# Three batches' ranks between the last keys and scores, two units' logits added from the banks, gates made while the first rows are gathered

## The diff under test

The ranks of the first three batches are multiplied out on TensorE between the last unit's key transposes and its scores, into another bank, and VectorE works on them in the step before, ahead of the last masks. The logits of the last two units, not of the last alone, are added by VectorE straight from the banks, and ScalarE no longer copies them. The one-hots of nine tiles of rows, not six, are made between those two units' additions, and nine, not twelve, at the end. ScalarE takes the square roots right after the last sum of squares, loads the exponential's table after the router's scalings, and takes the exponential ahead of the first expert tile; VectorE makes the gate operations ahead of the first tile's low part and ahead of the first tile. The loads of the feed-forward weights are issued after tile 3, not after tile 0.

```diff
@@ -88,6 +88,7 @@
     lgp_at = cur[0]
     lgp = sb("lgp", [P, NT, H, E])
     gate = sb("gate", [P, NT])
+    root = sb("root", [P, NT])
     row_t = sb("row_t", [P, MT + 1], i32)
     tok_t = sb("tok_t", [P, NT, 2], i32)
     gs = sb("gs", [P, NT])
@@ -178,7 +179,7 @@
     assert cur[0] <= lgp_at + NT * H * E * 4
     cur[0] = lgp_at
     sh = sb("sh", [P, NT, E])
-    rv = {n: sb("v_" + n, [P, NT]) for n in ("s0", "r", "sqr", "s", "sc", "sum")}
+    rv = {n: sb("v_" + n, [P, NT]) for n in ("r", "sqr", "s", "sc", "sum")}
     assert cur[0] <= early_end
     cur[0] = router_top
     assert cur[0] <= top
@@ -698,13 +699,13 @@
             if j == 0 and b >= 2:
 
                 act.wait_ge(x_out, CR + 16 * (b - 1))
-            last_unit = u == NU - 1
+            direct = u - (NU - 2)
             for hd in range(2):
                 act.wait_ge(pe_X, CR + 2 * u + hd + 1)
-                got = bank[(4 if last_unit else 6) + hd][:, 0:CH * (D + E)].rearrange("p (c n) -> p c n", c=CH)
+                got = bank[(4 if direct == 1 else 6) + hd][:, 0:CH * (D + E)].rearrange("p (c n) -> p c n", c=CH)
                 at = HD * j + D * hd
-                if last_unit:
-                    act.wait_ge(r_add, hd + 1)
+                if direct >= 0:
+                    act.wait_ge(r_add, 2 * direct + hd + 1)
                 else:
                     a.copy(lgp[:, CH * b:CH * b + CH, 2 * j + hd, :], got[:, :, D:D + E])
                 a.copy(xc[b % 2][:, :, at:at + D], got[:, :, 0:D]).then_inc(act_X, 1)
@@ -800,6 +801,7 @@
 
 
         act.wait_ge(act_ss, CR + NT)
+        a.activation(root[:], ss[:], ACT.Sqrt).then_inc(r_sqrt, 1)
         for i, ts in enumerate((slice(0, NE_T), slice(NE_T, NT))):
             act.wait_ge(r_high, i + 1)
             a.activation(hightok[:, ts, 0, :], high1h[:, ts, :], ACT.Copy, scale=lane[:, 0:1]).then_inc(r_lane, 1)
@@ -842,21 +844,22 @@
             if not first:
                 y_store(i - 1, 1 - par)
 
+        act.wait_ge(r_lane, 2)
+        a.activation(es[:, 6:7], ident[0:E, 0:1], ACT.Exp)
         x_high(0, 0)
+        act.wait_ge(r_sh, 1)
+        a.activation(sh[:], sh[:], ACT.Exp).then_inc(r_ex, 1)
         tile(0, 0, first=True)
 
+        tile(1, 1)
+
+        act.wait_ge(r_gate, 1)
+        act.dma_start(gd.rearrange("(p t) o -> p (t o)", p=P), gate[:]).then_inc(gate_out, 16)
+        tile(2, 0)
+        tile(3, 1)
         act.wait_ge(x_out, CR + 16 * B)
         for n, src in enumerate((m1, m2, m3, mo)):
             act.dma_start((*stg, stg_o)[n][:], kd(src)).then_inc(m_in[n], 16)
-        tile(1, 1)
-
-        a.activation(rv["s0"][:], ss[:], ACT.Sqrt).then_inc(r_sqrt, 1)
-        tile(2, 0)
-        act.wait_ge(r_sh, 1)
-        a.activation(sh[:], sh[:], ACT.Exp).then_inc(r_ex, 1)
-        tile(3, 1)
-        act.wait_ge(r_gate, 1)
-        act.dma_start(gd.rearrange("(p t) o -> p (t o)", p=P), gate[:]).then_inc(gate_out, 16)
         with act.Fori(2, GT // 2) as g:
             tile(2 * g, 0)
             tile(2 * g + 1, 1)
@@ -1030,7 +1033,7 @@
         def rank_early(lk, ranked):
 
             dve.wait_ge(ranked, 1)
-            got = bank[0][:, 0:E * NE_T].rearrange("p (e t) -> p e t", e=E)
+            got = bank[2][:, 0:E * NE_T].rearrange("p (e t) -> p e t", e=E)
             lk(d.tensor_tensor(pm18[:, 0:E, :], got, hg[:, 0:E, :], ALU.mult))
             lk(d.tensor_reduce(rank18[:], t_e(pm18[:, 0:E, :]), AX.X, ALU.add))
             lk(d.tensor_copy(rank_i[:], rank18[:]))
@@ -1038,10 +1041,9 @@
                d.tensor_scalar(rhi_i[:], rank_i[:], 7, None, ALU.logical_shift_right))
             lk(d.tensor_copy(lowf[:, 0:NE_T], low_i[:]), d.tensor_copy(hg[:, E, :], rhi_i[:]))
 
-        def low_onehot(b):
-            for c in range(CH):
-                t = CH * b + c
-                d.tensor_scalar(low1[b][:, c, :], iot_b[:], lowf[:, t:t + 1], None, ALU.is_equal).then_inc(r_1h, 1)
+        def low_onehot(t):
+            d.tensor_scalar(low1[t // CH][:, t % CH, :], iot_b[:], lowf[:, t:t + 1], None, ALU.is_equal
+                            ).then_inc(r_1h, 1)
 
         def step(u):
             j = u % UPB
@@ -1061,6 +1063,8 @@
                 scans(u + 3, (j + 3) % UPB)
             if u + 1 < NU:
                 scale_q(u + 1, (j + 1) % UPB)
+            if u == NU - 2:
+                rank_early(link, r_rank)
             if u + 2 < NU:
                 recip(u + 2, (j + 2) % UPB)
                 scale_k(u + 2, (j + 2) % UPB)
@@ -1087,11 +1091,10 @@
         dve.wait_ge(act_kT, 2 * NU)
         d.tensor_scalar(stepwise[:], bank[5][:, HC * P:HC * P + 1], 2.0 * NU * P - 0.5, None, ALU.is_lt
                         ).then_inc(fl_set, 1)
-        rank_early(link, r_rank)
 
         with if_stepwise(dve):
 
-            dve.sem_inc(r_add, 2)
+            dve.sem_inc(r_add, 4)
             dve.wait_ge(act_ss, CR + NT)
             dve.wait_ge(x_out, CR + 16 * B)
             dve.wait_ge(act_UA, CR + 5 * NU)
@@ -1118,28 +1121,32 @@
             dve.wait_ge(s_lg, 1)
             choose_early(slow_link, s_run)
             rank_early(slow_link, s_rank)
-            low_onehot(0)
+            for t in range(9):
+                low_onehot(t)
         with dve.Else():
             last6 = slice(NE_T, NT)
-            dve.wait_ge(act_X, CR + 2 * (NU - 1))
-            d.tensor_reduce(lg[:, last6, :], lgp[:, last6, 0:H - 2, :].rearrange("p t j e -> p t e j"),
+            dve.wait_ge(act_X, CR + 2 * (NU - 2))
+            d.tensor_reduce(lg[:, last6, :], lgp[:, last6, 0:H - 4, :].rearrange("p t j e -> p t e j"),
                             AX.X, ALU.add).then_inc(s_lg, 1)
             dve.wait_ge(s_lg, 1)
-            low_onehot(0)
-            for hd in range(2):
-                dve.wait_ge(pe_X, CR + 2 * (NU - 1) + hd + 1)
-                part = bank[4 + hd][:, 0:CH * (D + E)].rearrange("p (c n) -> p c n", c=CH)[:, :, D:D + E]
+            for n, (u, hd) in enumerate(((NU - 2, 0), (NU - 2, 1), (NU - 1, 0), (NU - 1, 1))):
+                if n == 2:
+                    for t in range(9):
+                        low_onehot(t)
+                dve.wait_ge(pe_X, CR + 2 * u + hd + 1)
+                part = bank[(6, 4)[n // 2] + hd][:, 0:CH * (D + E)].rearrange("p (c n) -> p c n", c=CH)[:, :, D:D + E]
                 d.tensor_tensor(lg[:, last6, :], lg[:, last6, :], part, ALU.add).then_inc(r_add, 1)
-                dve.wait_ge(r_add, hd + 1)
-
-
-        dve.wait_ge(r_add, 2)
+                dve.wait_ge(r_add, n + 1)
+
+
+        dve.wait_ge(r_add, 4)
         d.tensor_copy(h7[:, 0:E, 0:1], run18[:, :, NE_T - 1:NE_T])
         d.memset(beg9[:, E:E + 1], 1.0)
         choose(link, slice(NE_T, NT), cand6, h7[:, 0:E, 1:CH + 1])
         d.tensor_tensor_scan(run7[:].rearrange("p e t -> p (e t)"), seg7[:],
                              h7[:, 0:E, :].rearrange("p e t -> p (e t)"), 0.0, ALU.mult, ALU.add).then_inc(r_run, 1)
-        low_onehot(1)
+        for t in range(9, 15):
+            low_onehot(t)
 
         dve.wait_ge(r_rank, 2)
         got = bank[1][:, 0:E * (CH + 1)].rearrange("p (e t) -> p e t", e=E)
@@ -1168,8 +1175,8 @@
         for i, ts in enumerate(parts):
             dve.wait_ge(r_high, i + 1)
             d.tensor_tensor(hightok[:, ts, 1, :], high1h[:, ts, :], slots(tileno, ts), ALU.mult).then_inc(r_tile, 1)
-        low_onehot(2)
-        low_onehot(3)
+        for t in range(15, NT):
+            low_onehot(t)
         link(d.tensor_copy(seven(rw["cnt"][:]), got[:, :, CH:CH + 1]))
 
         dve.wait_ge(r_ss, 1)
@@ -1202,6 +1209,11 @@
         d.tensor_scalar(other_t[:], tsum[:, 1, :], -1.0, 1.0, ALU.mult, ALU.add)
         d.tensor_scalar(nth_t[:], tsum[:, 0, :], 1.0, None, ALU.add)
         d.tensor_copy(first_t[:], tsum[:, 2, :])
+        link(d.tensor_tensor(sh[:], lg[:], over(mx24[:], NT), ALU.subtract))
+        dve.wait_ge(r_sqrt, 1)
+        exact_norm(root[:], ss[:], rv["s"][:], rv["r"][:], rv["sqr"][:])
+        link(d.reciprocal(rv["sc"][:], rv["s"][:]))
+        d.tensor_tensor(sh[:], sh[:], over(rv["sc"][:], NT), ALU.mult).then_inc(r_sh, 1)
         x_low(0, 0)
 
         link(d.scalar_tensor_tensor(rw["step"][:], rw["nt"][:], float(P), rw["cnt"][:], ALU.mult, ALU.subtract))
@@ -1256,20 +1268,13 @@
                 split_high(i - 1, 1)
             h_low(i)
 
-        tile(0, 0, first=True)
-        tile(1, 1)
-        link(d.tensor_tensor(sh[:], lg[:], over(mx24[:], NT), ALU.subtract))
-        dve.wait_ge(r_sqrt, 1)
-        exact_norm(rv["s0"][:], ss[:], rv["s"][:], rv["r"][:], rv["sqr"][:])
-        link(d.reciprocal(rv["sc"][:], rv["s"][:]))
-        d.tensor_tensor(sh[:], sh[:], over(rv["sc"][:], NT), ALU.mult).then_inc(r_sh, 1)
-        tile(2, 0)
         dve.wait_ge(r_ex, 1)
         link(d.tensor_reduce(rv["sum"][:], sh[:], AX.X, ALU.add))
         link(d.tensor_scalar(rv["sum"][:], rv["sum"][:], 1e-9, None, ALU.add))
         d.reciprocal(gate[:], rv["sum"][:]).then_inc(r_gate, 1)
-        tile(3, 1)
```

(11 more changed lines are left out.)

## The computation

```python
for t in range(S):
    state = alpha[:, :, t, :, None] * state + np.einsum('bhd,bhe->bhde', k[:, :, t], v[:, :, t])
    y[:, :, t] = np.einsum('bhd,bhde->bhe', q[:, :, t], state)
x = y.transpose(0, 2, 1, 3).reshape(3072, 384)
xn = x / (np.linalg.norm(x, axis=-1, keepdims=True) + 1e-06)      # en likewise, from expert_emb
logits = xn @ en.T / tau
expert_idx = np.argmax(logits, axis=1)
probs = np.exp(logits - logits.max(-1, keepdims=True))
probs /= probs.sum(-1, keepdims=True) + 1e-09
gate_w = probs[np.arange(N), expert_idx]
for e in range(E):                                                # E = 8
    mask = expert_idx == e
    out[mask] = gate_w[mask, None] * (np.maximum(x[mask] @ w1[e], 0.0) @ w2[e])
h = np.maximum(np.maximum(out @ m1, out @ m2), out @ m3)
result = h @ mo
```

## The kernel as it stood

| what | value |
|---|---|
| time, median of 3 runs | 759.28 us (757.44 to 760.38) |
| the profiled execution | 759.96 us, span 758.2 us |
| TensorE matmul busy | 718.3 us, 95% |
| VectorE busy | 366.3 us, 48% |
| ScalarE busy | 261.8 us, 35% |
| GpSimd busy | 292.3 us, 39% |
| mean granted TensorE clock | 0.984 of full |

### Its profile

How to read it: one execution, slowest core, us unless ns; L and a number is a source line. 1 busy time by engine, 2 the same in 40 slices (tenths; PEclk the granted TensorE clock), 3 DMA queues, 4 the chain that set the end, 5 groups by cost and what they waited for, 6 DMA issues and landing times.

```text
span 758.2 us, 16523 instructions
## 1 busy us (share of the span) xinstructions
PE 718.3 (95%) x5514; PEld 633.3 (84%) x5515; DVE 366.3 (48%) x725; ACT 261.8 (35%) x635; POOL 292.3 (39%) x232
## 2 busy tenths in 40 slices
PE   5899999948899999999999999999999999999995
PEld 5788888836799999999998888888888888888885
DVE  7899898886733433333343266333233333333221
ACT  4888898751322222222222222112112112111110
POOL 5145444304708458181844967033131230320112
PEclk9999999979899999999999999999999999999998
DMA  9999973117903353333332021001011010000001
GB/s 198 213 196 232 220 181 66 66 66 276 391 33 119 139 201 120 130 119 131 118 130 87 24 65 31 12 33 53 11 43 32 25 38 21 21 21 0 14 28 43
DMA packets 128869, 74.72 MB, mean 99 GB/s; under 512 B 103512, under 2 KB 122080, under 8 KB 128800
## 3 DMA queue, kind: packets, MB, share of 16 engines
q1 hardware_dynamic: 116960, 53.22, 26.3%
q10 hardware_dynamic: 7744, 10.38, 3.7%
q0 software_dynamic: 4096, 10.24, 3.6%
HBM read 59.03 MB, written 14.79 MB: 97 GB/s over the span
## 4 chain that ended last, share of the span: by engine, by line
PE 76%; issue 12%; DVE 5%; POOL 1%; DMA 0%; DVEq 0%; POOLq 0%; ACT 0%
PE bank L1568 57%; PE bank L1358 3%; PE bank L1604 3%; PE bank L1452 3%; PE bank L1396 3%; PE bank L1463 2%; PE bank L1406 1%; PE bank L1440 1%; POOL out L588 1%; PE bank L1554 1%; PE bank L1385 1%; PE bank L1626 1%; DVE sh L1261 1%; DMA xg<-attention_rows,inv_i 0%; DVE low L1044 0%
## 5 line engine op out<-in xcount | busy, mean ns | idle before, releaser
L548 POOL TENSOR_TENSOR wsp<-raw,wsp 128x1536 f32 x28 | 103.7, 3725 | 95.4 <-DVE wsp L1238 95.4
L1568 PE MATMUL bank<-yh,mh 128*128 128x512 f32 x324 | 128.1, 396 | 0.0
L1568 PE MATMUL bank<-yh,ml 128*128 128x512 f32 x324 | 126.5, 390 | 0.0
L588 POOL DMA_INDIRECT out<-oo,tok_t x24 | 24.2, 1010 | 200.7 <-DVE oo L1295 200.7
L1568 PE MATMUL bank<-wsp,xh 128*128 (+1 forms) x324 | 87.5, 406 | 4.5 <-issue 3.9
L1568 PE MATMUL bank<-yl,mh 128*128 128x512 f32 x324 | 91.4, 390 | 0.0
L1568 PE MATMUL bank<-wsp,hTh 128*128 x432 | 81.9, 340 | 0.2 <-issue 0.2
L1568 PEld LDWEIGHTS bank<-wsp,xh 128*128 128x128 f32 x324 | 60.4, 193 | 17.4 <-issue 5.1
L889 ACT CAST gh<-t 128x512 fp32r<-128x512 f32 x36 | 22.3, 620 | 150.9 <-DVE t L1306 150.9
L1568 PEld LDWEIGHTS bank<-wsp,hTh 128*128 128x128 f32 x432 | 74.0, 188 | 0.5 <-issue 0.5
L1568 PEld LDWEIGHTS bank<-yl,mh 128*128 128x128 f32 x324 | 60.8, 188 | 13.0
(11 more groups left out here) (225 smaller groups left out, 1249.4 us busy)
## 6 DMA issues: line engine op xcount, KB each, us to landing
raw<-in_moe_w SPq DMA_DIRECT2D x14, 1536.0 KB, 8.0
expert_rows<-ye ACTq DMA_DIRECT2D x27, 193.0 KB, 3.4
yg<-expert_rows SPq DMA_DIRECT2D x24, 193.0 KB, 2.4
nat<-in_k SPq DMA_DIRECT2D x32, 144.0 KB, 3.1
nat<-in_q SPq DMA_DIRECT2D x32, 144.0 KB, 3.9
vt<-in_v SPq DMA_DIRECT2D x32, 144.0 KB, 2.9
attention_rows<-xc SPq DMA_DIRECT2D x4, 1152.0 KB, 6.8
nat<-in_alpha SPq DMA_DIRECT2D x30, 144.0 KB, 3.4
```

What stands on the lines that cost most here:

```text
L548: g.tensor_tensor(wsp[:, ds(to, 1), 1, n, part], raw[:, n:n + 1, part], wsp[:, ds(to, 1), 0, n, part].bitcast(f32), ALU.subtract).then_inc ...
L588: g.indirect_dma_start(out=out, out_offset=bass.IndirectOffsetOnAxis(ap=tok_t[:, i, 0:1], axis=0), in_=oo[i % 2][:], in_offset=None).then_ ...
L1568: last = mm(o, x, y, start=(n == 0), stop=(n == len(todo) - 1))
```

## On the chip

The edit saved 0.93% of the run time.

The changed kernel takes 752.01 us (median of 7 runs, 750.81 to 754.34) against 759.28 us before (7 runs beside it, 757.32 to 760.6): 7.3 us less. The ratio is 0.9907, its 95% interval 0.9887 to 0.9926. The profiled execution took 752.92 us, its span is 751.2 us (758.2 before), and VectorE was busy for 361.3 us (366.3 before).

A forecast was written before the change was run, and what follows sets the result against it. TensorE was taken to set the pace in the expert stage and VectorE to be the path behind attention. 6.06 + 1.3 + 0.5 - 0.1 = 7.8 us won gave 751.6 us, range 749.0 to 755.0.

The forecast's parts named there:

- large step: Expert stage, before the fourth tile: taking the gate operations out of the tiles wins the 6.06 us lost once there.
- one of the smaller ones: End of attention: 1.3 us won by the last logits' adds and 0.5 us by nine one-hots standing for twelve.
- gate operations no longer wait for GpSimd: Between expert tiles: first gate operation held VectorE 6.21 us beside a GpSimd split, delaying TensorE's ReLU; 6.06 us won.
- the gate work is free where it now stands: Before the first tile: about 2.2 us of gate operations fit VectorE's 1.78 us wait; about 0.1 us lost before first ReLU.
- the late loads do no harm: Feed-forward loads start some 30 us later, still far ahead of their use.
- what the end of attention brings: Behind attention: last adds end near 159.4, not 160.66, 1.3 us won; nine one-hots for twelve, 0.5 us won.
- the claim that VectorE alone is the path there: Behind attention VectorE is the path: last logits landed at 158.17 but were added only by 160.66, behind its other work.
- The slower outcome: First tiles: denser start leaves TensorE short of work, its clock halves, late loads delay an expert's weights; near 764 us, slower 0.02.

## Review

### Why the prediction was right in size, and where its steps missed

The prediction was 751.6 us (749.0 to 755.0), the measured time 752.01 us. Its large step held and one of the smaller ones was too large. Of the 7.3 us, about 6 come from the gate work and about 1.2 from the end of attention.

**Main cause, held: gate operations no longer wait for GpSimd.** I had said that the first gate operation was held beside a GpSimd split, and that this cost 6.06 us once. Before, VectorE came to the first gate operation at 195.14 us, 1 us after GpSimd had begun two splits of an expert's weights (194.16, 6.97 us together); the operation, 192 elements a lane from SBUF to SBUF (the core's memory for tensors, as against the banks that TensorE writes), took 6.21 us, to 0.2 us behind the end of the splits. Behind it stood the rest of the gate operations and the ReLU for TensorE's transposes. TensorE waited and then ran at half clock, 6.06 us in one tile. Four runs show the cause. With the gate work alone moved ahead of the tiles, the expert stage, from its first transposes of x to its last, is 252.8 us long instead of 258.9 (time 755.1 us, ratio 0.9940). With the gate work kept between the tiles but one tile later, where GpSimd isn't splitting, the stage is 252.8 us too (753.11 us, ratio 0.9930). With only the 6.21 us operation moved away, the next one, of 24 elements, was held for 5.52 us, the stage was 257.9 us long and the time 757.97 us. With the end of attention changed alone, and the gate work and the loads as before, the operation took 6.21 us again and the stage 258.0 us. No run took the splits themselves away; that they are what holds VectorE rests on the ends, which fall within 0.25 us behind theirs each time, and on the gate work one tile later, which ran at its own length beside the same weight loads.

The Trainium skill, page "SBUF — State Buffer", section "SBUF: two separate sides", says that VectorE and GpSimd share a pair of ports by an exclusive lock, which a VectorE operation with two inputs in SBUF or in a two-port mode needs, and that the loser is blocked for the other's whole instruction. The traces agree that VectorE is blocked, for 6.21 us with two inputs and for 5.52 us with one, though they don't show the mode of the one with one input. As to the length, the measurement decides: the block lasted over two GpSimd instructions.

**Held: the gate work is free where it now stands**, ahead of the first expert tile. I forecast that x's first low part would come 0.4 us later and the first ReLU 0.1 us. Between high part and low part 0.75 us pass now, 0.51 before: 0.24 us later. From TensorE's first up product to the ReLU it takes 4.43 us, 4.51 before: nothing lost.

**Held: the late loads do no harm.** The feed-forward weights, which I had said would still come far ahead of their use, are now asked for at 212.3 us and are first used at 419.1 us. Moving the gate work alone, with the loads in their old place, gave the same length of the stage, so they were no part of the gain either.

**Missed: what the end of attention brings.** I had 1.3 us from the last logits and 0.5 us from the one-hots, 1.8 together. Both were there on VectorE: the scan behind the last logits starts 13.82 us behind a mark, a fixed VectorE operation of the last unit but one, where it took 15.40 (1.58 us won), and nine one-hots take 0.42 us less than twelve. But from the mark to the first transposes of gathered rows only 1.24 us were won. The step that failed was the claim that VectorE alone is the path there. TensorE comes back from its own branch around the stepwise fallback (a slow path that these inputs don't take) 4.07 us after its last work of attention, and that became the later of the two: counted from VectorE's scan, its product of the last batch's ranks starts 1.13 us behind, where it had started 0.33 us behind. In the changed kernel without TensorE's branch and the code in it, it starts 0.33 us behind again, and the mark to the transposes takes 25.86 us instead of 26.98. So about 0.8 us of the gain turned into a new wait, which an idle time of 4.38 us in the same place before had covered.

The Trainium skill, page "Runtime: NRT & Kernel Launch", section "Instruction fetch mechanics", says that a taken branch whose target isn't among the instructions already held has to fetch it first. The traces show what passes, 4.07 us on TensorE against 1.19 us on VectorE (from 155.45, the end of the flag, to 156.64, the first sum) for its branch on the same flag, but none shows the fetch itself.

**Sum.** I had 6.06 for the gate work, 1.3 + 0.5 for the end of attention and -0.1 for the gate work's new place, 7.8 us together. The profiles give 6.0 + 1.24, and 0.3 behind the last transposes, less 0.47 by which the mark came later; the medians differ by 7.3. That the total came so near is in part luck: the 6.06 us were read from one execution, and a pause of 1.98 us in the kernel with the gate work still in place cost only 4.91 us (transposes 14.41 us apart, not 9.50). By the times, the gate work alone brought 4.6 us (2.8 to 6.3) and the other part alone 2.1 us (0.5 to 3.8). The slower outcome, a denser start at half clock, didn't come: the granted clock is 1.00 in tiles 0 to 3 (176 to 210 us).

### What to carry to other kernels

Small VectorE work from SBUF to SBUF that comes while GpSimd has large operations to do can cost what is left of GpSimd's work and not its own length: look at what GpSimd does in that stretch, and move the work to where GpSimd only issues gathers. When a chain of one engine is shortened, look at when the engine that takes over last became free: an idle time of 4 us ahead of it can be a branch and not slack. Compare single profiles from a mark inside the kernel, as the start alone differed by up to 4.2 us here.

### What the runs showed of the hardware that I had not expected

- VectorE was held over two GpSimd operations, not one. The splits of 3.52 and 3.51 us started at 194.16 and 197.62; VectorE's operation, waiting since 195.14, did not get in between and ended at 201.35. VectorE's operations that read a bank were not held: a ReLU at 196.24, beside a split in the kernel with the gate work one tile later, took its usual 0.69 us.
- One input and 24 elements are enough to be held: 5.52 us for an operation that takes 0.18 us elsewhere. In the kernel before, a step of its own was held too: of VectorE's 28 casts of weights from SBUF to SBUF (median 0.96 us), the one that began at 191.36, 0.98 us ahead of the end of a split (188.84, 3.50 us), took 1.80 us.
- The same pause of TensorE costs different amounts. Windows of the kernel with the change at the end of attention alone, the gate work and loads as before:

```profile
core 0: us, PE busy (x) PEld busy (x) DVE busy (x) ACT busy (x) POOL busy (x), PEclk, DMA share, GB/s
201.70:203.20 1.50, 0.66 (x4) 0.42 (x4) 1.25 (x4) 0.59 (x1) 0.90 (x1) 1.00 0.94 325
203.20:205.00 1.80, 1.71 (x5) 1.39 (x6) 0.59 (x1) 1.36 (x2) 0.00 (x0) 0.71 1.07 406
205.00:207.00 2.00, 2.00 (x6) 1.57 (x5) 0.83 (x3) 0.31 (x2) 0.00 (x0) 0.50 1.00 387
207.00:208.50 1.50, 1.50 (x7) 1.18 (x7) 0.00 (x0) 0.58 (x1) 0.00 (x0) 0.88 0.22 80
```

  After a pause of 1.98 us the clock (PEclk) was at 0.50 of full for about 3 us only, and the transposes came 14.41 us apart; before, after 2.02 us, it was there for about 6.5 us and they came 15.56 apart. With only the subtraction moved away, they came 14.11 us apart after a pause of 1.67 us. The 1.15 us between the first two, whose gate work is the same, are as large as what the end of attention wins, 1.24 us. They may be why that part alone measured better (2.1 us by the ratio of 0.9972), but its interval reaches from 0.5 to 3.8 us, and each spacing is from one execution, so this is not shown. In the whole change no pause that long is left (the longest from 176 to 212 us is 1.13 us). What decides how long the clock stays low was not tried.
- Around a branch on the same flag, 4.07 us passed on TensorE between its work ahead of the branch and behind it, and 1.19 us on VectorE from the flag to its first operation.
